# The local scores' mask on VectorE instead of TensorE, and the low part of g on GpSimd, in the chunks with attention

## Chip, cores and metric

The kernel runs on one core of one Trainium2 chip. The metric is the device time of one execution in microseconds. The kernel before took 972.03 us (median of 3 runs, 971.94 to 973.83).

## What is computed

The reference, cut to what matters. The attention adds a downsampled and a local (masked) attention; two feed-forward blocks follow.

```python
# B, H, S, D = 4, 8, 576, 64; factor = 4
mask = np.abs(pos[:, None] - pos[None, :]) < factor
scores = scale * np.matmul(q, k.transpose(0, 1, 3, 2))
scores = np.where(mask, scores, -1000000000.0)
scores = scores - np.max(scores, axis=-1, keepdims=True)
attn = np.exp(scores)
attn = attn / (np.sum(attn, axis=-1, keepdims=True) + 1e-09)
out_local = np.matmul(attn, v)
x = (out_up + out_local)            # then tokens x 512: 2304 x 512
# first block
h = x @ w_in                        # 512 -> 2048
g = h * np.cos(h)
y = g @ w_out                       # 2048 -> 512
# second block: rms norm, silu(gate) * val, 512 -> 1536 -> 512
```

## The kernel before

The 2304 tokens are worked in six chunks of 384. The first block's products are each made of three matmuls, from a high and a low part of both operands; a chunk has 16 steps of up (12 matmuls into one of three PSUM banks), and the down product of step f (9 matmuls) is issued three steps later, when both parts of g for that step are in one of the three slots of `ring`.

The attention of batch 0 runs ahead of all chunks (`Wide`). The attention of batches 1, 2 and 3 runs in pieces between the steps of chunks 0, 1 and 2 (`Narrow`), four pairs of heads in each; the tables `PE_WHERE` and `BESIDE_WHERE` give the step and half where each piece stands. Every engine runs its own program in fixed order, and semaphores tie them together.

In chunk 0 GpSimd also splits the second sixteen of the 32 weight units of the first block (two operations on 128x512 each), sums the downsampled values and multiplies the probabilities by the reciprocals of their sums. TensorE needs unit 2f for up and unit 2f+1 for down of step f.

In `local`, three matmuls of a bf16 identity with `maskb` write the mask into the bank, and ten 64x64 matmuls add the scores of the ten windows.

Of the kernel before, what the change touches and what calls it, by code (L numbers as in the profile page):

```python
# [5 lines left out]
F32 = mybir.dt.float32  # L6
F32R = mybir.dt.float32r
BF16 = mybir.dt.bfloat16
# [73 lines left out]
def attention_and_two_mlps(nc, qk, vwin, vgrp, w1, wgv, w2, rms_g, const, wsplit, out):  # L82

    def at(name, shape, dtype, offset):
        return nc.alloc_sbuf_tensor_at(name, shape, dtype, offset=offset)
# [21 lines left out]
    def keep(name, shape, dtype):  # L107
        n = math.prod(shape[1:]) * (2 if dtype == BF16 else 4)
        t = at(name, shape, dtype, small[0])
        small[0] += (n + 31) // 32 * 32  # L110
        assert small[0] <= small[1], name
        return t

    ident = keep("ident", [P, P], F32)
    identb = keep("identb", [P, P], BF16)
    maskb = keep("maskb", [P, 3, WIN], BF16)
    gcol = keep("gcol", [P, KT], F32)
    consts = keep("consts", [P, 2], F32)
    lmax = keep("lmax", [P, 2, TP], F32)
# [4 lines left out]
    ssq = keep("ssq", [P, TT], F32)  # L124
    msq = keep("msq", [P, TT], F32)
    rinv = keep("rinv", [P, TT], F32)
    mhalf = keep("mhalf", [P, TT], F32)
    ones = keep("ones", [P, 1], F32)
    spare = keep("spare", [P, 4], F32)
    unused = keep("unused", [P, 1], F32)  # L130


# [19 lines left out]
    part(xy_at + 3 * KT * THIRD * 4, xs_at)  # L152
    buffers["qk"] += buffer_of("qk_more", [P, 2, S], PAIRS - 2)
    buffers["vw"] += buffer_of("vw_more", [P, 6, P], PAIRS - 2)
    raw_const = at("raw_const", [P, P + 3 * WIN], F32, xs_at)

    xa = at("xa", [P, KT, CH], F32, slots_at)
    xb = at("xb", [P, KT, CH], F32, slots_at + KT * CH * 4)
# [33 lines left out]
    def sem(name):  # L192
        return nc.alloc_semaphore(name)
# [24 lines left out]
    group_in = [sem(f"group_in{i}") for i in range(U1 // GU)]  # L218
    const_in = sem("const_in")
    g_in = sem("g_in")  # L220
    setup = sem("setup")
    setup_dve = sem("setup_dve")
    zeroed = sem("zeroed")
# [251 lines left out]

    def pool_program(pool):
        g = nc.gpsimd
        g.memset(mhalf[:, :], -0.5).then_inc(setup, 1)
        g.memset(ones[:, :], 1.0).then_inc(setup, 1)

        g.memset(rinv[:, :], 1.0).then_inc(rinv_ready, 1)
        hold(pool, setup, 2)
# [3 lines left out]
        def value_sums(kind, b, j):  # L486

            n = PAIRS * b + j
            for s in range(2):
                vg = kind.vg[j][s]  # L490

                hold(pool, kind.vg_in[j], 32 if kind is Wide else 16 * (2 * loads(kind, b, j) - 1 + s))
                g.tensor_tensor(vg[0:QT, :, 0:2, :], vg[0:QT, :, 0:2, :], vg[0:QT, :, 2:4, :], ALU.add).then_inc(vt_ready, 1)  # L493
                hold(pool, vt_ready, 2 * n + s + 1)
                if kind is Narrow and s == 0:
                    hold(pool, pv_done, n)
                vd = kind.vd[j][:, :, :].rearrange("p (k s) d -> p k s d", s=2)[0:QT, :, s, :]
                g.tensor_tensor(vd, vg[0:QT, :, 0, :], vg[0:QT, :, 1, :], ALU.add).then_inc(vd_ready, 1)
                hold(pool, vd_ready, 2 * n + s + 1)
# [11 lines left out]
        def split_unit(slot, order, hi_here=True):  # L511

            bank, i = divmod(slot, BANK)
            raw, hi, lo = raw_of(bank, i), part_of(bank, i, 0), part_of(bank, i, 1)
            hold(pool, group_in[order // GU], 16)
            if hi_here:
                g.tensor_tensor(hi, raw, ones[:, 0:1].to_broadcast([P, 512]), ALU.mult).then_inc(unit_hi, 1)
            hold(pool, unit_hi, order + 1)
            g.tensor_tensor(lo, raw, hi.bitcast(F32), ALU.subtract).then_inc(unit_ready, 1)  # L519
            hold(pool, unit_ready, order + 1)  # L520
# [6 lines left out]
            for u in range(UP * j, UP * j + UP):  # L527
                split_unit(u, u, hi_here=False)

        def batch(b, units=(0,) * PAIRS):  # L530

            first = U_EARLY
            for j in range(PAIRS):
                value_sums(Narrow, b, j)
                normalise(Narrow, b, j, 0)
                normalise(Narrow, b, j, 1)
                for u in range(first, first + units[j]):
                    split_unit(u, u)
                first += units[j]
            scale_y(b - 1)  # L540

        def scale_y(c):

            hold(pool, ssq_ready, TT * c + TT)
            g.tensor_scalar(msq[:, :], ssq[:, :], 1.0 / DM, 1e-6, ALU.mult, ALU.add).then_inc(ms_ready, 1)
            hold(pool, ms_ready, c + 1)
            g.tensor_tensor(rinv[:, :], msq[:, :], mhalf[:, :], ALU.pow).then_inc(rinv_ready, 1)
            hold(pool, rinv_ready, c + 2)
            for t in range(TT):
                hold(pool, y_copied, TT * c + TT + t + 1)  # L550
                g.tensor_tensor(y_tile(c, t), y_tile(c, t), rinv[:, t:t + 1].to_broadcast([P, 512]), ALU.mult).then_inc(y_scaled, 1)


        batch(1, (5, 5, 5, 1))
        with pool.Fori(2, B) as b:
            batch(b)
        def gate_sum(f, step):
# [301 lines left out]
    def dve_program(dve):  # L859
# [4 lines left out]
        dve.wait_ge(const_in, 16)  # L864
        v.tensor_copy(ident[:, :], raw_const[:, 0:P]).then_inc(setup_dve, 1)
        v.tensor_copy(identb[:, :], raw_const[:, 0:P]).then_inc(setup_dve, 1)
        v.tensor_copy(maskb[:, :, :].rearrange("p a b -> p (a b)"), raw_const[:, P:P + 3 * WIN]).then_inc(setup_dve, 1)

        def down_qk(kind, b, j):

# [20 lines left out]
        def less_local_max(kind, b, j, s):  # L891

            n = PAIRS * b + j
            u = 2 * n + s
            sl = kind.sl[s].rearrange("p (t k) -> p t k", k=WIN)
            dve.wait_ge(local_scores, u + 1)
            v.tensor_reduce(lmax[:, s, :], sl, axis=AX.X, op=ALU.max).then_inc(lmax_ready, 1)
            dve.wait_ge(lmax_ready, u + 1)
            free = n - kind.lag
            if not (isinstance(free, int) and free < 0):  # L900
                dve.wait_ge(pv_done, free + 1)

            v.memset(kind.prob[j][:, s, TP, :], 0.0)
            v.tensor_tensor(kind.prob[j][:, s, 0:TP, :], sl, lmax[:, s, :].unsqueeze(2).to_broadcast([P, TP, WIN]), ALU.subtract).then_inc(diff_ready, 1)
# [133 lines left out]
        def hidden(c, attention, last=False):  # L1038

            if attention:  # L1040
                attend(c, -1, 1)
            for f in range(F1):
                w = ub[:, f % 2, :]
                dve.wait_ge(up_done, F1 * c + f + 1)
                if f >= 2:
                    dve.wait_ge(glo_ready, F1 * c + f - 1)
                v.tensor_scalar(w, HB[f % NH], 0.25, MAGIC, ALU.add, ALU.add).then_inc(angle0, 1)  # L1047
                dve.wait_ge(angle0, F1 * c + f + 1)
                v.scalar_tensor_tensor(w, w, MAGIC, HB[f % NH], ALU.subtract, ALU.subtract).then_inc(angle_ready, 1)  # L1049
                if attention:  # L1050
                    attend(c, f, 0)
                if f:
                    g_low(c, f - 1)
                dve.wait_ge(cos_ready, F1 * c + f + 1)
                v.scalar_tensor_tensor(w, HB[f % NH], 2.0 * math.pi, w, ALU.mult, ALU.mult).then_inc(g_done, 1)
                if attention:
                    attend(c, f, 1)
                if last:
                    second_mlp_begins(f)
            g_low(c, F1 - 1)  # L1060
            if attention:
                attend(c, F1, 0)
                attend(c, F1, 1)

        def copy_y(c):
            for t in range(TT):
# [1 line left out]
                v.tensor_copy(y_tile(c, t), YB[t]).then_inc(y_copied, 1)  # L1068


        v.memset(spare[:, 0:1], 0.0).then_inc(g_done, NH)
        v.memset(spare[:, 1:2], 0.0).then_inc(y_copied, TT)
        split_x(0, range(KT - 1))
        add_up(Wide, 0, PAIRS - 1)
        split_x(0, range(KT - 1, KT))
# [87 lines left out]
    def pe_program(pe):  # L1163
        t_ = nc.tensor

        def local(kind, b, j, s):

            n = PAIRS * b + j
            u = 2 * n + s
            q, k = (kind.qk[j][64 * s:64 * s + 64, a, :] for a in range(2))  # L1170
            if kind is Narrow:
                if s == 0:
                    pe.wait_ge(x_ready, n)
                else:
                    pe.wait_ge(diff_ready, u)
            elif u > 1:
                pe.wait_ge(diff_ready, u - 1)
            if s == 0:
                pe.wait_ge(kind.qk_in[j], 16 * loads(kind, b, j))
            sl = kind.sl[s]  # L1180
            t_.matmul(sl[:, 0:WIN], identb[:, :], maskb[:, 0, :], start=True, stop=False, skip_group_check=True)
            t_.matmul(sl[:, WIN:(TP - 1) * WIN].rearrange("p (t k) -> p t k", k=WIN), identb[:, :],
                      maskb[:, 1:2, :].to_broadcast([P, TP - 2, WIN]), start=False, stop=False, skip_group_check=True)
            t_.matmul(sl[:, (TP - 1) * WIN:TP * WIN], identb[:, :], maskb[:, 2, :], start=False, stop=False, skip_group_check=True)
            for w in range(NW):
                half, t = w % 2, w // 2
                ins = t_.matmul(sl[64 * half:64 * half + 64, t * WIN:t * WIN + WIN], q[:, Q0[w]:Q0[w] + WIN], k[:, K0[w]:K0[w] + WIN],  # L1187
                                start=False, stop=w >= NW - 2, skip_group_check=True)
            ins.then_inc(local_scores, 1)

        def downsampled(kind, b, j, s):
# [311 lines left out]
```

## Time and profile before

| | before |
|---|---|
| time, median of 3 | 972.03 us |
| profiled execution, span | 972.3 us |
| TensorE matmul busy | 951.9 us (98%) |
| VectorE busy | 591.2 us (61%) |
| ScalarE busy | 411.0 us (42%) |
| GpSimd busy | 308.9 us (32%) |
| chain that ended last | PE 91%, POOL 3%, DVE 2% |
| granted TensorE clock | full in all 40 slices |

The profiled execution's span of 972.3 us is within 0.3 us of the median time, so its rows can be read as those of a usual run. Busy shares are averages over the whole span; chunks 0 to 2, where the change acts, lie between about 59 and 340 us.

### The profile page before, as it was taken

To read this page: it belongs to the slowest core of one execution; us is meant where nothing else is said; L and a number is where in the kernel's file an instruction comes from. 1 tells how busy PE (TensorE), PEld (TensorE's weight loads), DVE (VectorE), ACT (ScalarE), POOL (GpSimd) and SP (SyncE) were. 2 spreads that over 40 slices of the span, in tenths; PEclk is the share of its full clock that TensorE was granted. 3 is DMA by queue.
4 is the path that set the end of the run, shared out by engine and by line. 5 is a ranking of instruction groups with operands and counts; after the bars stand their busy time and mean duration, and the time that the engine had idled before them with its cause. 6 is when DMAs were issued, how large, how long until landed. Compare 5 with 4: busy or idle time off the path is not lost.

```text
span 972.3 us, 17493 instructions
## 1 busy us (share of the span) xinstructions
PE 951.9 (98%) x6104; PEld 848.5 (87%) x6104; DVE 591.2 (61%) x1225; ACT 411.0 (42%) x889; POOL 308.9 (32%) x366
## 2 busy tenths in 40 slices
PE   7899999999999999999999999999999999999998
PEld 5678888888888899999989988899899899999997
DVE  6668777776876675675768554445644456544344
ACT  4435445544644454454544433334422234433232
POOL 5948873221422165486474220011200002000000
PEclk9999999999999999999999999999999999999999
DMA  9622211111111134354345665555565555575631
GB/s 290 219 71 99 79 54 54 54 53 54 53 55 53 50 128 150 130 195 169 140 161 185 261 210 148 152 157 159 146 217 151 152 161 162 154 227 162 163 98 65
DMA packets 66173, 132.31 MB, mean 136 GB/s; under 512 B 7088, under 2 KB 7216, under 8 KB 66096
## 3 DMA queue, kind: packets, MB, share of 16 engines
q1 hardware_dynamic: 66096, 131.27, 42.8%
q8 instruction: 50, 0.82, 0.3%
q14 instruction: 27, 0.22, 0.1%
HBM read 104.50 MB, written 26.74 MB: 135 GB/s over the span
## 4 chain that ended last, share of the span: by engine, by line
PE 91%; POOL 3%; DVE 2%; issue 1%; ACT 1%; DMA 1%; SPq 0%; POOLq 0%; ACTq 0%; DVEq 0%
PE ps L1268 28%; PE ps L1270 27%; PE ps L1269 27%; POOL W L519 2%; PE ps L1187 1%; PE ps L1204 1%; PE ps L1342 1%; PE ps L1245 1%; PE ps L1221 1%; PE ps L1237 1%; DMA qk<-qk 1%; PE ps L1224 1%; DVE xs L960 0%; POOL vg_more L493 0%; POOL prob L505 0%
## 5 line engine op out<-in xcount | busy, mean ns | idle before, releaser
L1268 PE MATMUL ps<-xo,wu 128*128 128x384 f32 x504 | 168.7, 335 | 1.5 <-DVE gate_a L1090 1.5
L1269 PE MATMUL ps<-xo,wu 128*128 128x384 f32 x504 | 169.9, 337 | 0.0
L1270 PE MATMUL ps<-xo,wu 128*128 128x384 f32 x504 | 169.4, 336 | 0.0
L1268 PE MATMUL ps<-xs,W 128*128 128x384 f32 x384 | 134.6, 350 | 0.9 <-DVE xs L960 0.9
L1270 PE MATMUL ps<-xs,W 128*128 128x384 f32 x384 | 130.5, 340 | 0.0
L1269 PE MATMUL ps<-xs,W 128*128 128x384 f32 x384 | 130.1, 339 | 0.0
L1268 PE MATMUL ps<-W,ring 128*128 128x512 f32 x288 | 116.4, 404 | 0.1
L1270 PE MATMUL ps<-W,ring 128*128 128x512 f32 x288 | 113.4, 394 | 0.0
L1269 PE MATMUL ps<-W,ring 128*128 128x512 f32 x288 | 113.2, 393 | 0.0
L751 ACT ACTIVATE ub<-ub,consts 128x384 f32<-128x384 f32 x96 | 59.1, 616 | 104.9 <-DVE ub L1049 104.2
L1268 PEld LDWEIGHTS ps<-xo,wu 128*128 128x128 f32 x504 | 94.7, 188 | 8.2 <-DVE gate_a L1090 1.8
L1269 PEld LDWEIGHTS ps<-xo,wu 128*128 128x128 f32 x504 | 94.6, 188 | 6.7
L1270 PEld LDWEIGHTS ps<-xo,wu 128*128 128x128 f32 x504 | 94.7, 188 | 0.0
L1270 PE MATMUL ps<-wo,ring 128*128 128x512 f32 x216 | 85.7, 397 | 0.0
L1269 PE MATMUL ps<-wo,ring 128*128 128x512 f32 x216 | 85.4, 395 | 0.0
L1268 PE MATMUL ps<-wo,ring 128*128 128x512 f32 x216 | 85.3, 395 | 0.1
L1047 DVE TENSOR_SCALAR ub<-ps 128x384 f32<-128x384 f32 x96 | 53.0, 552 | 49.3 <-PE ps L1270 49.2
L1095 DVE TENSOR_TENSOR val_b<-val_b,ps 128x384 f32<-128x384 f32 x36 | 20.0, 555 | 98.8 <-ACT val_b L798 98.7
L1268 PEld LDWEIGHTS ps<-xs,W 128*128 128x128 f32 x384 | 73.1, 190 | 6.3 <-issue 1.7
L1269 PEld LDWEIGHTS ps<-xs,W 128*128 128x128 f32 x384 | 73.2, 191 | 1.9
L964 DVE TENSOR_TENSOR ring<-ub,ring 128x384 fp32r<-128x384 f32 x96 | 67.1, 699 | 10.9 <-ACT ring L684 10.6
L1270 PEld LDWEIGHTS ps<-xs,W 128*128 128x128 f32 x384 | 73.1, 190 | 0.0
(132 smaller groups left out, 1730.4 us busy)
## 6 DMA issues: line engine op xcount, KB each, us to landing
wu<-wsplit SPq DMA_DIRECT2D x252, 256.0 KB, 2.8
wsplit<-wp SPq DMA_DIRECT2D x84, 256.0 KB, 2.0
W_raw<-w SPq DMA_DIRECT2D x8, 1024.0 KB, 14.6
qk<-qk SPq DMA_DIRECT2D x14, 576.0 KB, 4.2
gv<-wgv SPq DMA_DIRECT2D x12, 512.0 KB, 3.7
vw<-vwin SPq DMA_DIRECT2D x14, 384.0 KB, 3.2
out<-XY SPq DMA_DIRECT2D x18, 256.0 KB, 3.6
vg<-vgrp SPq DMA_DIRECT2D x26, 144.0 KB
```

Source lines behind the costliest of these rows:

```text
L519: g.tensor_tensor(lo, raw, hi.bitcast(F32), ALU.subtract).then_inc(unit_ready, 1)
L751: a.activation(v, v, ACT.Sin, scale=-2.0 * math.pi, bias=consts[:, 1:2]).then_inc(cos_ready, 1)
L964: v.tensor_tensor(ring[:, f % 3, 1, :], ub[:, f % 2, :], ring[:, f % 3, 0, :].bitcast(F32), ALU.subtract).then_inc(glo_ready, 1)
L1047: v.tensor_scalar(w, HB[f % NH], 0.25, MAGIC, ALU.add, ALU.add).then_inc(angle0, 1)
L1095: v.tensor_tensor(vb[:, :], vb[:, :], CB, ALU.add).then_inc(vb_ready, 1)
L1187: ins = t_.matmul(sl[64 * half:64 * half + 64, t * WIN:t * WIN + WIN], q[:, Q0[w]:Q0[w] + WIN], k[:, K0[w]:K0[w] + WIN], start=False, stop ...
L1204: ins = t_.matmul(kind.sd[s][:, t * SD:t * SD + SD], q[:, t * QT:t * QT + QT], k, start=True, stop=True)
L1221: t_.transpose(kind.pt[:, k * P:k * P + P], kind.prob[j][:, s, 2 * k:2 * k + 2, :].rearrange("p a b -> p (a b)"), ident[:, :])
L1224: ins = t_.transpose(kind.ptd[:, k * SD + t * QT:k * SD + t * QT + QT], kind.probd[j][0:QT, s, t, k * QT:k * QT + QT], ident[0:QT, 0:QT])
L1268: t_.matmul(dst, a_lo, b_hi, start=first, stop=False, skip_group_check=True)
L1269: t_.matmul(dst, a_hi, b_lo, start=False, stop=False, skip_group_check=True)
L1270: return t_.matmul(dst, a_hi, b_hi, start=False, stop=last, skip_group_check=True)
```

## The change

Four things change together.

- In `Narrow` the mask matmuls are gone from `local`, the window matmuls start their own accumulation, and VectorE adds the mask (now stored for all five tiles) to the scores in PSUM and writes the sum to `prob`; the maximum and the subtraction then read `prob`. TensorE's second `local` of a pair waits for `masked` instead of `diff_ready`.
- In `Wide` one matmul over all 320 columns writes the mask instead of three.
- In the chunks with attention, `g_low` (low part of g, 128x384) goes from VectorE to GpSimd.
- GpSimd's attention batch goes by the steps of the chunk: one `g_low` in each, the pair's work in every fourth, and in chunk 0 two weight units in each of eight chosen steps, instead of five, five, five and one after the four pairs.

```diff
     def g_low(c, f):                       # GpSimd, new
+            hold(pool, ghi_ready, F1 * c + f + 1)
+            g.tensor_tensor(ring[:, f % 3, 1, :], ub[:, f % 2, :], ring[:, f % 3, 0, :].bitcast(F32), ALU.subtract).then_inc(glo_ready, 1)
...
-        def batch(b, units=(0,) * PAIRS):
+        def batch(b, units=(0,) * (F1 + 1)):
             first = U_EARLY
-            for j in range(PAIRS):
-                value_sums(Narrow, b, j)
-                normalise(Narrow, b, j, 0)
-                normalise(Narrow, b, j, 1)
-                for u in range(first, first + units[j]):
+            for f in range(1, F1 + 1):
+                g_low(b - 1, f - 1)
+                if f % PAIRS == 1:
+                    value_sums(Narrow, b, f // PAIRS)
+                    normalise(Narrow, b, f // PAIRS, 0)
+                    normalise(Narrow, b, f // PAIRS, 1)
+                for u in range(first, first + units[f]):
                     split_unit(u, u)
-                first += units[j]
+                first += units[f]
             scale_y(b - 1)
...
-        batch(1, (5, 5, 5, 1))
+        batch(1, (0, 0, 2, 2, 2, 0, 2, 2, 2, 0, 2, 2, 0, 0, 0, 0, 0))
...
             dve.wait_ge(local_scores, u + 1)
+            if kind is Narrow:
+                dve.wait_ge(pv_done, free + 1)
+                v.tensor_tensor(kind.prob[j][:, s, 0:TP, :], sl, maskb[:, :, :], ALU.add).then_inc(masked, 1)
+                dve.wait_ge(masked, u + 1 - 2 * PAIRS)
+                sl = kind.prob[j][:, s, 0:TP, :]
             v.tensor_reduce(lmax[:, s, :], sl, axis=AX.X, op=ALU.max).then_inc(lmax_ready, 1)
...
-                if f:
+                if f and not attention:
                     g_low(c, f - 1)
...
-                    pe.wait_ge(diff_ready, u)
+                    pe.wait_ge(masked, u - 2 * PAIRS)
...
-            t_.matmul(sl[:, 0:WIN], identb[:, :], maskb[:, 0, :], start=True, stop=False, skip_group_check=True)
-            t_.matmul(sl[:, WIN:(TP - 1) * WIN].rearrange("p (t k) -> p t k", k=WIN), identb[:, :],
-                      maskb[:, 1:2, :].to_broadcast([P, TP - 2, WIN]), start=False, stop=False, skip_group_check=True)
-            t_.matmul(sl[:, (TP - 1) * WIN:TP * WIN], identb[:, :], maskb[:, 2, :], start=False, stop=False, skip_group_check=True)
+            if kind is Wide:
+                t_.matmul(sl, identb[:, :], maskb[:, :, :].rearrange("p t k -> p (t k)"), start=True, stop=False, skip_group_check=True)
             for w in range(NW):
...
-                                start=False, stop=w >= NW - 2, skip_group_check=True)
+                                start=kind is Narrow, stop=kind is Narrow or w >= NW - 2, skip_group_check=True)
```

## Rows read from the trace of the kernel before

**Rows 1.** The timeline of TensorE in chunk 0: start, length, line, operation.

```profile
85.08 0.20 PE L1181 MATMUL ps<-maskb,identb 128*128 128x64 bf16 x1
85.33 0.80 PE L1187 MATMUL ps<-qk 64*64 64x64 f32 x20
```

**Rows 2.** The timeline of GpSimd in chunk 0, from its first split weight unit.

```profile
75.96 1.24 POOL L517 TENSOR_TENSOR W<-W_raw,ones 128x512 fp32r<-128x512 f32 x1
77.27 1.29 POOL L519 TENSOR_TENSOR W<-W_raw,W 128x512 fp32r<-128x512 f32 x1
...
89.17 0.72 POOL L493 TENSOR_TENSOR vg<-vg 72x256 f32<-72x256 f32 x1
...
97.60 1.04 POOL L517 TENSOR_TENSOR W<-W_raw,ones 128x512 fp32r<-128x512 f32 x1
```

**Rows 3.** The chain that ended last: the values of two pairs, at steps 8 and 12.

```profile
102.62 0.64 PE ps L1237 x8
...
125.86 0.64 PE ps L1237 x8
```

More of the change, by code:

```diff
@@ L115, in attention_and_two_mlps @@
     identb = keep("identb", [P, P], BF16)
-    maskb = keep("maskb", [P, 3, WIN], BF16)
+    maskb = keep("maskb", [P, TP, WIN], BF16)
     gcol = keep("gcol", [P, KT], F32)
@@ L126, in attention_and_two_mlps @@
     rinv = keep("rinv", [P, TT], F32)
-    mhalf = keep("mhalf", [P, TT], F32)
-    ones = keep("ones", [P, 1], F32)
-    spare = keep("spare", [P, 4], F32)
+    fixed = keep("fixed", [P, TT + 1], F32)
+    mhalf, ones = fixed[:, 0:TT], fixed[:, TT:TT + 1]
     unused = keep("unused", [P, 1], F32)
@@ L154, in attention_and_two_mlps @@
     buffers["vw"] += buffer_of("vw_more", [P, 6, P], PAIRS - 2)
-    raw_const = at("raw_const", [P, P + 3 * WIN], F32, xs_at)
+    raw_const = at("raw_const", [P, P + TP * WIN], F32, xs_at)
     xa = at("xa", [P, KT, CH], F32, slots_at)
@@ L220, in attention_and_two_mlps @@
     g_in = sem("g_in")
+    masked = sem("masked")
     setup = sem("setup")
@@ L477, in pool_program @@
         g = nc.gpsimd
-        g.memset(mhalf[:, :], -0.5).then_inc(setup, 1)
-        g.memset(ones[:, :], 1.0).then_inc(setup, 1)
+        g.memset(mhalf, -0.5).then_inc(setup, 1)
+        g.memset(ones, 1.0).then_inc(setup, 1)
         g.memset(rinv[:, :], 1.0).then_inc(rinv_ready, 1)
@@ L516, in split_unit @@
             if hi_here:
-                g.tensor_tensor(hi, raw, ones[:, 0:1].to_broadcast([P, 512]), ALU.mult).then_inc(unit_hi, 1)
+                g.tensor_tensor(hi, raw, ones.to_broadcast([P, 512]), ALU.mult).then_inc(unit_hi, 1)
             hold(pool, unit_hi, order + 1)
@@ L528, in pool_program, with g_low @@
                 split_unit(u, u, hi_here=False)
-        def batch(b, units=(0,) * PAIRS):
+        def g_low(c, f):
+            hold(pool, ghi_ready, F1 * c + f + 1)
+            g.tensor_tensor(ring[:, f % 3, 1, :], ub[:, f % 2, :], ring[:, f % 3, 0, :].bitcast(F32), ALU.subtract).then_inc(glo_ready, 1)
+        def batch(b, units=(0,) * (F1 + 1)):
             first = U_EARLY
-            for j in range(PAIRS):
-                value_sums(Narrow, b, j)
-                normalise(Narrow, b, j, 0)
-                normalise(Narrow, b, j, 1)
-                for u in range(first, first + units[j]):
+            for f in range(1, F1 + 1):
[5 more added lines that the diff above has]
+                for u in range(first, first + units[f]):
                     split_unit(u, u)
-                first += units[j]
+                first += units[f]
             scale_y(b - 1)
@@ L546, in scale_y @@
             hold(pool, ms_ready, c + 1)
-            g.tensor_tensor(rinv[:, :], msq[:, :], mhalf[:, :], ALU.pow).then_inc(rinv_ready, 1)
+            g.tensor_tensor(rinv[:, :], msq[:, :], mhalf, ALU.pow).then_inc(rinv_ready, 1)
             hold(pool, rinv_ready, c + 2)
@@ L866, in dve_program @@
         v.tensor_copy(identb[:, :], raw_const[:, 0:P]).then_inc(setup_dve, 1)
-        v.tensor_copy(maskb[:, :, :].rearrange("p a b -> p (a b)"), raw_const[:, P:P + 3 * WIN]).then_inc(setup_dve, 1)
+        v.tensor_copy(maskb[:, :, :].rearrange("p a b -> p (a b)"), raw_const[:, P:P + TP * WIN]).then_inc(setup_dve, 1)
         def down_qk(kind, b, j):
@@ L895, in less_local_max @@
             sl = kind.sl[s].rearrange("p (t k) -> p t k", k=WIN)
+            free = n - kind.lag
             dve.wait_ge(local_scores, u + 1)
+            if kind is Narrow:
[3 more added lines that the diff above has]
+                sl = kind.prob[j][:, s, 0:TP, :]
             v.tensor_reduce(lmax[:, s, :], sl, axis=AX.X, op=ALU.max).then_inc(lmax_ready, 1)
             dve.wait_ge(lmax_ready, u + 1)
-            free = n - kind.lag
-            if not (isinstance(free, int) and free < 0):
+            if kind is Wide and not (isinstance(free, int) and free < 0):
                 dve.wait_ge(pv_done, free + 1)
@@ L1059, in hidden @@
                     second_mlp_begins(f)
-            g_low(c, F1 - 1)
             if attention:
@@ L1063, in hidden @@
                 attend(c, F1, 1)
+            else:
+                g_low(c, F1 - 1)
         def copy_y(c):
@@ L1068, in copy_y @@
                 v.tensor_copy(y_tile(c, t), YB[t]).then_inc(y_copied, 1)
-        v.memset(spare[:, 0:1], 0.0).then_inc(g_done, NH)
-        v.memset(spare[:, 1:2], 0.0).then_inc(y_copied, TT)
+        v.memset(lmax[:, 0, 0:1], 0.0).then_inc(g_done, NH)
+        v.memset(lmax[:, 0, 1:2], 0.0).then_inc(y_copied, TT)
         split_x(0, range(KT - 1))
@@ L1481 @@
     gain = inputs["moe2_rms_g"].reshape(KT, P).T
-    const = np.zeros((P, P + 3 * WIN), np.float32)
+    const = np.zeros((P, P + TP * WIN), np.float32)
     const[:, 0:P] = np.eye(P)
     i, j = np.arange(WIN)[:, None], np.arange(WIN)[None, :]
-    for n, t in enumerate((0, 1, TP - 1)):
+    for t in range(TP):
         for half in range(2):
             off = Q0[2 * t + half] - K0[2 * t + half]
-            const[WIN * half:WIN * half + WIN, P + WIN * n:P + WIN * n + WIN] = np.where(abs(i + off - j) < FACTOR, 0.0, NEG)
+            const[WIN * half:WIN * half + WIN, P + WIN * t:P + WIN * t + WIN] = np.where(abs(i + off - j) < FACTOR, 0.0, NEG)
     nc = bacc.Bacc("TRN2", target_bir_lowering=False, num_devices=1)
```

## The prediction

> TensorE is the bound in chunks 0 to 2: it waits for almost nothing there, so what it sheds comes off the end, and what stalls it is added.
>
> It sheds the mask matmuls. From the first of them to the first window matmul is 0.25 us [rows 1]; for 24 halves of pairs that is 5.9 us. VectorE has one more add per half and 48 subtractions fewer, so it is relieved, though the mask's add stands early in the chain to the exponentials; I allow 1 us for that.
>
> The price is in GpSimd's order, which now lies on TensorE's path, because down of step f needs the low part of g that GpSimd makes. In chunk 0 five weight units took 13.2 us, or 5.3 us for two, and a pair's sums and normalising 8.4 us with its wait for a load [rows 2]. A low part, three quarters as wide as a unit's 1.29 us subtraction [rows 2], should take about 1.0 us. So a step with two units costs GpSimd 6.3 us and a step with a pair 9.4 us, where TensorE's step is 5.8 us, four in 23.2 us [rows 3]. From 75.96 us, eight unit steps, two pair steps and one more low part come to about 70 us: the low part for down of step 14 is ready near 146 us. TensorE would have wanted it near 135.5 us, two steps past the values at 125.86 us less its own 2 us [rows 3]. So chunk 0 is held up by some 10 us, partly through VectorE, which may not overwrite g before its low part is made. In chunks 1 and 2 GpSimd has no units and keeps up.
>
> The sum is 972.0 - 5.9 + 1 + 10, so about 977 us.
>
> The strongest way to the other side: if the two parts of slack, TensorE's lead of three steps and shorter GpSimd operations beside a less busy VectorE, absorb chunk 0's lag, only the mask's gain is left and the time is about 967 us.
>
> I predict 977 us, between 966 and 985 us. Chances: faster by over 0.2% 0.28, within 0.2% 0.10, slower by over 0.2% 0.62.

## The result and the profile after

The changed kernel took 994.36 us (median of 4 runs, 994.07 to 995.81), the kernel before beside it 972.44 us: a ratio of 1.0223, with a 95% interval of 1.021 to 1.0235. The change makes the kernel 22 us slower.

| | before | after |
|---|---|---|
| time, median | 972.44 us | 994.36 us |
| profiled execution, span | 972.3 us | 992.5 us |
| TensorE busy | 951.9 us (98%) | 953.8 us (96%) |
| VectorE busy | 591.2 us | 576.9 us |
| GpSimd busy | 308.9 us | 352.3 us |
| chain that ended last | PE 91%, POOL 3%, DVE 2% | PE 84%, POOL 8%, DVE 3% |
| mean granted TensorE clock | 0.999 | 0.993 |

A profile's span is about 1.8 us shorter than the time of its run, in every run on record. The kernel before takes about 972.1 us in most runs and about 973.9 us in the others, and its span of 972.3 us belongs to one of the longer ones; so the two spans differ by 20.2 us where the medians differ by 22. TensorE does less work and is busy longer. That is no contradiction: a matmul at a lower clock is busy for longer, as the rows of chunk 1 below show.

The tables by stretch, first of before and then of after, have one row for each chunk with attention, cut where GpSimd takes up the norm behind the chunk. Columns: length, TensorE's busy time (instructions), granted clock, share of the DMA engines, GB/s.

```profile
59.00:155.20 96.20, 96.01 (x806) 1.00 0.23 74
155.20:248.70 93.50, 93.00 (x802) 1.00 0.18 56
248.70:342.10 93.40, 93.14 (x802) 1.00 0.19 59
```

```profile
59.00:168.20 109.20, 97.11 (x779) 0.95 0.20 67
...
168.20:265.80 97.60, 93.94 (x779) 0.98 0.17 54
...
265.80:362.30 96.50, 92.24 (x778) 1.00 0.17 57
```

Chunk 0 is 13.0 us longer, chunk 1 4.1 us, chunk 2 3.1 us: all of the 20.2 us by which the spans differ. Idle time of TensorE (length less busy) rose from 0.2 to 12.1 us in chunk 0, from 0.5 to 3.7 us and from 0.3 to 4.3 us in the other two. The clock fell to 0.95 and 0.98 in the first two.

What TensorE waited for in chunk 0, in the waits of after (line, releaser, us in total, times, longest):

```profile
PE ps L1197 <- DVE XY L891: 4.2, 2, 3.2
PE ps L1247 <- issue: 2.8, 1, 2.8
PE ps L1231 <- POOL probd L508: 2.0, 1, 2.0
PE ps L1278 <- POOL ring L532: 1.5, 1, 1.5
PE ps L1197 <- DVE prob L906: 1.0, 1, 1.0
PE ps L1214 <- ACT probd L630: 0.5, 1, 0.5
```

L1278 is down, and it waits for the low part on GpSimd (L532) for only 1.5 us. The longest wait is that of the local scores (L1197), for VectorE's sum of the attention's output (L891) of the pair before. The stop of 2.8 us ahead of the values (L1247) has no releaser in the table; it ends 0.1 us after VectorE's copy of the transposed probabilities (L946), which the values need. Both times VectorE is late because it may not overwrite g (L1058) before GpSimd has made its low part:

```profile
108.95 0.56 DVE L1058 TENSOR_SCALAR ub<-ps 128x384 f32<-128x384 f32 x1 [3.17 <-POOL ring L532]
...
111.74 1.14 DVE L891 TENSOR_TENSOR XY<-ps,od 128x116 f32 x7
112.93 1.33 PE L1197 MATMUL ps<-qk 64*64 64x64 f32 x20 [3.18 <-DVE XY L891]
...
136.12 0.56 DVE L1058 TENSOR_SCALAR ub<-ps 128x384 f32<-128x384 f32 x1 [3.54 <-POOL ring L532]
137.19 0.45 DVE L946 COPY probd<-ps 72x288 f32<-72x288 f32 x1
137.74 0.71 PE L1247 MATMUL ps<-probd,vd 72*64 72x144 f32 x8 [2.76 <-issue]
```

So most of GpSimd's lag reaches TensorE through VectorE and the attention: 8.0 of the 12.0 us in the table end with VectorE, 3.5 us with GpSimd itself.

GpSimd's timeline in the same chunk, which answers to [rows 2]: start, length, line.

```profile
74.41 1.00 POOL L532 TENSOR_TENSOR ring<-ub,ring 128x384 fp32r<-128x384 f32 x1
...
80.34 0.99 POOL L532 TENSOR_TENSOR ring<-ub,ring 128x384 fp32r<-128x384 f32 x1
...
92.41 1.01 POOL L532 TENSOR_TENSOR ring<-ub,ring 128x384 fp32r<-128x384 f32 x1
...
97.49 0.73 POOL L493 TENSOR_TENSOR vg<-vg 72x256 f32<-72x256 f32 x1 [2.58 <-DMA vg<-vgrp]
...
101.91 1.01 POOL L532 TENSOR_TENSOR ring<-ub,ring 128x384 fp32r<-128x384 f32 x1
...
140.92 1.96 POOL L532 TENSOR_TENSOR ring<-ub,ring 128x384 fp32r<-128x384 f32 x2
```

GpSimd rests between 74 and 142 us only while it waits for a load, 2.5 to 2.6 us at each pair. A step with two units takes 5.9 us (74.41 to 80.34), a step with a pair 9.5 us (92.41 to 101.91).

### The profile page after: what moved, and what is told of

The parts are those of the page before. It is cut to its first block, busy times and chain, and to the rows that moved or that the text cites. A ratio compares the mean times of both kernels' runs of the same rounds, so it can differ in the third digit from the quotient of the medians.

```text
span 992.5 us, 17429 instructions
## 1 busy us (share of the span) xinstructions
PE 953.8 (96%) x6016; PEld 846.5 (85%) x6016; DVE 576.9 (58%) x1201; ACT 410.7 (41%) x889; POOL 352.3 (35%) x414
## 4 chain that ended last, share of the span: by engine, by line
PE 84%; POOL 8%; DVE 3%; issue 2%; DMA 1%; ACT 1%; POOLq 0%; DVEq 0%; SPq 0%; ACTq 0%
PE ps L1278 26%; PE ps L1280 26%; PE ps L1279 26%; POOL W L519 2%; PE ps L1197 1%; PE ps L1214 1%; POOL prob L505 1%; PE ps L1352 1%; DMA vg<-vgrp 1%; POOL probd L508 1%; PE ps L1255 1%; POOL ring L532 1%; PE ps L1231 1%; PE ps L1247 1%; POOL vg L493 1%
## 5 line engine op out<-in xcount | busy, mean ns | idle before, releaser
L1278 PE MATMUL ps<-xo,wu 128*128 128x384 f32 x504 | 168.6, 335 | 1.5 <-DVE gate_a L1102 1.5
L1278 PE MATMUL ps<-xs,W 128*128 128x384 f32 x384 | 134.3, 350 | 0.4 <-DVE xs L971 0.4
L1278 PE MATMUL ps<-W,ring 128*128 128x512 f32 x288 | 117.3, 407 | 6.4 <-POOL ring L532 6.4
L1278 PEld LDWEIGHTS ps<-xo,wu 128*128 128x128 f32 x504 | 94.6, 188 | 8.3 <-DVE gate_a L1102 1.8
L1058 DVE TENSOR_SCALAR ub<-ps 128x384 f32<-128x384 f32 x96 | 53.1, 553 | 70.5 <-PE ps L1280 47.9
L1278 PE MATMUL ps<-wo,ring 128*128 128x512 f32 x216 | 85.3, 395 | 0.1
L1278 PEld LDWEIGHTS ps<-xs,W 128*128 128x128 f32 x384 | 73.0, 190 | 5.8 <-issue 1.7
L1278 PEld LDWEIGHTS ps<-W,ring 128*128 128x128 f32 x288 | 54.6, 190 | 19.2 <-issue 9.9
```

What stands on the lines that cost most here:

```text
L1278: t_.matmul(dst, a_lo, b_hi, start=first, stop=False, skip_group_check=True)
```

## Why chunks 1 and 2 are longer, read from the trace

There GpSimd has no units and is idle for most of the time. Its timeline and TensorE's at the start of chunk 1:

```profile
174.58 1.02 POOL L532 TENSOR_TENSOR ring<-ub,ring 128x384 fp32r<-128x384 f32 x1 [2.11 <-ACT ring L690]
...
179.85 0.73 POOL L493 TENSOR_TENSOR vg<-vg 72x256 f32<-72x256 f32 x1 [2.83 <-DMA vg<-vgrp]
...
184.24 0.66 POOL L508 TENSOR_TENSOR probd<-probd,recip 72x288 f32<-72x288 f32 x1 [0.18 <-POOL prob L505]
...
185.24 1.96 POOL L532 TENSOR_TENSOR ring<-ub,ring 128x384 fp32r<-128x384 f32 x2 [0.34 <-POOL probd L508]
186.33 0.56 DVE L1058 TENSOR_SCALAR ub<-ps 128x384 f32<-128x384 f32 x1 [1.92 <-POOL ring L532]
186.38 0.47 PE L1278 MATMUL ps<-W,ring 128*128 128x512 f32 x1 [2.46 <-POOL ring L532]
...
187.15 0.39 PE L1278 MATMUL ps<-W,ring 128*128 128x512 f32 x1
187.38 0.55 PE L1279 MATMUL ps<-W,ring 128*128 128x512 f32 x1
...
188.59 0.63 PE L1279 MATMUL ps<-W,ring 128*128 128x512 f32 x1
189.01 0.63 PE L1280 MATMUL ps<-W,ring 128*128 128x512 f32 x1
```

The first three steps of a chunk have no down, so TensorE passes through them quickly. GpSimd makes the low part of step 0 at 174.58 us, as soon as the high part is there, and is then held by the first half's sums, by the wait for the second half's load and by both normalisings. Only then comes the low part of step 1, at 185.24 (the row x2 holds steps 1 and 2), and down of that step waits 2.46 us for it. Chunk 2 has the same wait, 2.5 us.

The last rows show what can come on top of a wait. The matmuls of down start 0.23 us apart at 187.15 and 0.42 us apart at 188.59. The granted clock was 0.83 between 181 and 191 us. So part of this stretch ran at the lower level of 1.2 GHz, after TensorE had waited 0.9, 0.3 and 2.5 us within ten microseconds. In chunk 0 the stretch from 109.9 to 120 us has 0.66, around the wait of 3.2 us. But in chunk 2 TensorE waited 1.4, 0.4 and 2.5 us at the same three places, and there the clock stayed full (1.00 from 276 to 284 us and from 284 to 294 us). The Trainium skill (Advanced Engine Details and Errata, Clock Domains) says that TensorE's clock is gated to 1.2 GHz when it idles, and that a power limiter throttles it. Chunks 0 and 1 agree with the first, since the clock fell where TensorE had waited; chunk 2 shows that such waits do not always bring the fall, and no run tells the two causes apart.

## The experiments

All were timed in turns with the kernel before, on the same chip within each group. Its median was 972.24, 972.48 and 972.55 us in the three groups.

### The two halves apart

`mask_alone`: the mask on VectorE; the low part back on VectorE, GpSimd's order as before.

```diff
-        def g_low(c, f):            # GpSimd
-                if f and not attention:
+                if f:
                     g_low(c, f - 1)     # VectorE
...
-        batch(1, (0, 0, 2, 2, 2, 0, 2, 2, 2, 0, 2, 2, 0, 0, 0, 0, 0))
+        batch(1, (5, 5, 5, 1))
```

> The mask on VectorE, with the low part of g back on VectorE and GpSimd's order as before. Theory A (the whole loss is GpSimd's: the low parts it makes late hold up TensorE and VectorE): this is faster than the kernel before. The profiles give the size: from the start of chunk 1's values at step 5 to the chunk's end TensorE needed 0.9 us less after the change for six halves of pairs, 0.16 us each, so 24 of them give 3.8 us and I expect 968 to 969 us. Theory B (the mask's add at the head of the chain to the exponentials costs more than the matmuls give back; the waits of TensorE for the downsampled exponentials grew to 0.9 and 1.4 us in chunks 1 and 2): 972 us or more, and a third or more of the 22 us stays.

It took 975.51 us, ratio 1.0038 (1.0024 to 1.0052): slower than before, not faster. Theory A as stated fell. B had forecast 7 us or more of the loss to stay; 3.3 us stayed, and B's reason was not the main one. TensorE's waits in chunks 1 and 2:

```profile
PE ps L1207 <- DVE qkd L876: 4.1, 2, 2.1
PE ps L1207 <- ACT probd L624: 2.7, 2, 1.3
```

The larger one is for VectorE's first operation of the loop's next turn (L876), and VectorE's timeline shows that it was late without waiting for any semaphore ("issue"):

```profile
150.89 2.13 DVE L1073 COPY XY<-ps 128x512 f32 x3 [1.67 <-ACT ub L774]
...
155.64 1.35 DVE L876 TENSOR_REDUCE qkd<-qk 128x288 f32<-128x1152 f32 x1 [2.62 <-issue]
```

Neither the kernel before nor the changed one has this stop. The bodies of VectorE's loop differ in length. Against the kernel before, this kernel's has 8 adds and 8 waits more, 16 instructions in all; the changed kernel's has these 16 too, but 16 subtractions and their 16 waits fewer.

`glow_alone`: the low part on GpSimd in the new order, the mask on TensorE.

```diff
-                dve.wait_ge(pv_done, free + 1)
-                v.tensor_tensor(kind.prob[j][:, s, 0:TP, :], sl, maskb[:, :, :], ALU.add).then_inc(masked, 1)
...
-                    pe.wait_ge(masked, u - 2 * PAIRS)
+                    pe.wait_ge(diff_ready, u)
...
+            # the three mask matmuls, as before
```

> The low part of g on GpSimd in the new order, with the mask on TensorE as before. Theory A: the loss of the changed kernel and the mask's 4 us on top: 996 to 999 us. Theory B: clearly less than the changed kernel, below 990 us, since the longer chain on VectorE is gone.

995.8 us, ratio 1.0236 (1.0219 to 1.0253). The move of the low part alone carries the whole loss; the mask's move takes about 1 us off it, which lies within the intervals, and not the 4 us that theory A had added.

### GpSimd's order, and its amount

`early`: the changed kernel with another order at a pair.

```diff
             for f in range(1, F1 + 1):
-                g_low(b - 1, f - 1)
                 if f % PAIRS == 1:
-                    value_sums(Narrow, b, f // PAIRS)
-                    normalise(Narrow, b, f // PAIRS, 0)
-                    normalise(Narrow, b, f // PAIRS, 1)
+                    j = f // PAIRS
+                    # the low part stands between the two halves' sums
+                    value_sums(Narrow, b, j, lambda: g_low(b - 1, f - 1))
+                    normalise(Narrow, b, j, 0)
+                    g_low(b - 1, f)
+                    normalise(Narrow, b, j, 1)
+                elif f % PAIRS != 2:
+                    g_low(b - 1, f - 1)
```

> The changed kernel with GpSimd's order altered only at a pair: the first half's value sums stand ahead of the low part of g, which fills the wait for the second half's load, and the next low part stands between the two normalisings and not behind both. Nothing is computed less. Theory A1 (in chunks 1 and 2 the loss is the low part for step 1, made at 185.2 us behind the load's wait of 2.8 us and both normalisings): chunks 1 and 2 get back 3 us or more each, and chunk 0 gets back the filled gaps of 1 us each at steps 5 and 9, together 7 to 10 us: 984 to 987 us. Rival (the start of these chunks is lost to the mask's add ahead of the exponentials): within 2 us of the changed kernel, 992 us or more.

984.02 us, ratio 1.0117 (1.01 to 1.0134): 10.3 us come back by order alone, the upper end of what A1 expected. By chunks it came otherwise than expected: 2.6, 4.7 and 1.6 us in the profiles, where A1 had 3 us or more for each of chunks 1 and 2. By chunk, from this kernel's table by stretch:

```profile
59.00:165.60 106.60, 96.02 (x781) 0.97 0.20 66
165.60:258.50 92.90, 91.94 (x779) 1.00 0.18 56
258.50:353.40 94.90, 93.40 (x778) 0.98 0.18 58
```

Chunk 1 (92.9 us) is now shorter than before the change (93.5 us). Chunk 2 has the same work in the same order and is 2.0 us longer. It has one wait of 1.4 us where chunk 1 has one of 1.0 us, and behind it the clock was 0.84 over 10.6 us, while chunk 1 ran at full clock. So 0.4 us more of waiting went with 2 us of time; that it brought the lower clock is not shown.

`act_hi`: the changed kernel with the high parts of chunk 0's 16 units on ScalarE.

```diff
-                    split_unit(u, u)                    # GpSimd: two operations
+                    split_unit(u, u, hi_here=False)     # GpSimd: one
...
+        cosines(0, True, highs=(0, 2, 2, 2, 0, 2, 2, 2, 0, 2, 2, 0, 0, 0, 0, 0))
+        split_x(1, True)
+        squares(0)
-        with act.Fori(0, ACH) as c:
+        with act.Fori(1, ACH) as c:
```

> The changed kernel with the high parts of the 16 weight units of chunk 0 made on ScalarE, two behind the sine of each of eight steps, so that GpSimd has 16 operations of 1.04 us fewer in chunk 0 (17 us); chunk 0 of ScalarE's program stands outside its loop. Theory A2 (GpSimd's sum of work is what holds chunk 0 up, 13 us): chunk 0 gets back 10 us or more, 982 to 985 us; about 8 us stay in chunks 1 and 2. Rival (chunk 0's loss is the order and the chain of waits among the engines, as in chunks 1 and 2, and not GpSimd's sum): it gets back 5 us at most, 989 us or more.

981.0 us, ratio 1.008 (1.0064 to 1.0097): 13.4 us come back, a little more than expected. The table by stretch:

```profile
59.00:154.00 95.00, 92.02 (x778) 1.00 0.23 77
154.00:251.60 97.60, 93.89 (x779) 0.98 0.17 54
251.60:349.50 97.90, 93.86 (x778) 0.98 0.17 56
```

Chunk 0 went from 109.2 to 95.0 us, as short as before the change, and chunks 1 and 2 stayed slow. So GpSimd's amount of work held up chunk 0, with at most 2.6 us for its order, and its order the other two. This edit also takes ScalarE's chunk 0 out of its loop, for which no run is a control.

`act_hi_early`: both remedies.

> The changed kernel with both remedies: the high parts of chunk 0's units on ScalarE, and GpSimd's value sums ahead of the low part at a pair with the next low part between the normalisings. Theory A (GpSimd's late low parts, in chunk 0 by its sum of work and in chunks 1 and 2 by its order, are the cause, with the clock that falls after TensorE's waits): the gains add, 981.0 less 3 to 7 us for chunks 1 and 2, and 0 to 1 in chunk 0: 973 to 977 us. Rival (both remedies act on the same loss): 979 us or more.

972.05 us, ratio 0.9997 (0.9988 to 1.0006): all of the loss is gone; theory A had expected 973 to 977 us. The two remedies alone gave 10.3 and 13.4 us, 23.7 us together; both at once gave 22.3 us, so they add but for 1.4 us. No wait for a low part is longer than 0.2 us. The rival fell.

`combo`: as that, and one of TensorE's pieces of a chunk's first pair half a step later.

```diff
-    PE_WHERE = (((1, 0), (2, 0), (3, 0), (4, 0), (4, 1), (5, 0)),
+    PE_WHERE = (((1, 0), (2, 0), (3, 1), (4, 0), (4, 1), (5, 0)),
```

> As the kernel with both remedies, and TensorE's second downsampled scores of the first pair of each chunk stand behind down of step 3 and not ahead of it. They waited 0.5, 1.0 and 1.4 us for ScalarE's exponentials there, and in one chunk of the kernel with the pair order alone the clock was at 0.84 for 10 us behind it. If those waits are what is left, this takes another 3 to 5 us off: 969 to 972 us. If the scores wait as long in the new place, nothing changes.

971.43 us, ratio 0.9993 (0.9984 to 1.0002). The waits for ScalarE (2.9 us) are gone, but down of step 0 now waits 2.6 us for GpSimd in three places: the wait has moved. The expected 3 to 5 us did not come: against the kernel with both remedies it is 0.6 us, within the intervals.

### The mask

`nomask`: the kernel before without the mask's matmuls in batches 1 to 3, so that the local softmax of these batches is not masked.

```diff
+            if kind is Wide:
                 t_.matmul(sl[:, 0:WIN], identb[:, :], maskb[:, 0, :], start=True, stop=False, skip_group_check=True)
...
-                                start=False, stop=w >= NW - 2, skip_group_check=True)
+                                start=kind is Narrow, stop=kind is Narrow or w >= NW - 2, skip_group_check=True)
```

> The kernel before with the mask left out of the local scores of batches 1 to 3 (its matmuls gone from TensorE, nothing in their place on VectorE), so that it prices what the matmuls cost TensorE. By the distance of 0.25 us from the first mask matmul to the first window matmul, 24 times: 5.9 us, 966 us. By what the changed kernel gained in its undisturbed stretches (0.16 us each): 3.8 us, 968.4 us.

969.35 us, ratio 0.9967 (0.9955 to 0.9979): 3.1 us, nearer to the 3.8 than to the 5.9. The traces show why. The last matmul ahead of the scores and the first window matmul, first of before and then of this kernel:

```profile
84.85 0.39 PE L1270 MATMUL ps<-W,ring 128*128 128x512 f32 x1
...
85.33 0.80 PE L1187 MATMUL ps<-qk 64*64 64x64 f32 x20
```

```profile
82.90 0.39 PE L1271 MATMUL ps<-W,ring 128*128 128x512 f32 x1
83.22 0.45 PE L1188 MATMUL ps<-qk 64*64 64x64 f32 x8
```

The distance is 0.48 us with the mask and 0.32 us without it, and 0.42 and 0.27 us where up stands ahead. A half thus sheds 0.15 to 0.16 us, 24 halves 3.7 us. TensorE's waits for the downsampled exponentials grew from 0.8 to 1.4 us, which leaves the 3.1.

`mask_unrolled`: `mask_alone` with VectorE's chunks written out. `before_unrolled`: the same edit in the kernel before.

```diff
-        with dve.Fori(0, ACH) as c:
+        for c in range(ACH):
             hidden(c, True)
```

> The kernel with only the mask moved to VectorE, its three chunks with attention written out one after another in VectorE's program and not in a loop; the work is the same. Theory C (with both the mask's adds and the low parts in its loop VectorE stops 2.6 us at each of the two returns of the loop, in which it waits for no semaphore, and TensorE waits 2.1 us of each): the stops vanish, 4 to 5 us come back, 970 to 972 us. Rival (the loss is in the mask's add ahead of the exponentials): 974 us or more.

> The kernel before with VectorE's three chunks with attention written out and not in a loop, the control for the kernel with only the mask moved and no loop. The kernel before has no stop at the loop's return, so no change is expected: 972 to 973 us. If writing out is itself worth 1 us or more, the mask on VectorE is worth nothing.

970.70 us, ratio 0.9982 (0.9973 to 0.9991), and 971.65 us, ratio 0.9989 (0.998 to 0.9998). VectorE's stop is gone (no row shows a wait for "issue"), and some 5 us with it; the control shows that about 1 us of them comes from writing out as such. This kernel's rows:

```profile
150.87 2.13 DVE L1073 COPY XY<-ps 128x512 f32<-128x512 f32 x3 [1.68 <-ACT ub L774]
152.92 1.34 DVE L876 TENSOR_REDUCE qkd<-qk 128x288 f32<-128x1152 f32 x1
```

The two were timed in different groups. By the ratios the mask on VectorE is worth 0.07% against its control, 0.7 us (1.0 us by the medians), with intervals of 0.09% on either side: not clear of noise. TensorE's waits for the exponentials were 3.0 us in the profile, against 0.3 us in the control and 0.8 us in the kernel before.

`before_padded`: the kernel before with one tiny operation more in each step of VectorE's loop.

```diff
                 if attention:
                     attend(c, f, 0)
+                    v.memset(spare[:, 2:3], 0.0)
```

> The kernel before with one memset of a single column more in each of the 16 steps of VectorE's loop over the chunks with attention, which gives its loop as many operations more as the kernel with only the mask moved has. Theory C (a longer loop body makes VectorE stop at the loop's return): two stops of about 2.6 us appear ahead of the first sum of q and k of a chunk, TensorE waits about 2 us for each, 975 to 977 us. Rival (the stop in the kernel with only the mask moved comes from what the mask's adds wait for): no stop, within 1 us of the kernel before.

978.01 us, ratio 1.005 (1.0036 to 1.0064), 1 us above what theory C expected, with the stop in VectorE's timeline:

```profile
151.77 2.13 DVE L1069 COPY XY<-ps 128x512 f32 x3 [1.68 <-ACT ub L774]
156.42 1.35 DVE L876 TENSOR_REDUCE qkd<-qk 128x288 f32<-128x1152 f32 x1 [2.52 <-issue]
```

Sixteen memsets of one column in the loop's body bring the stop into a kernel that had none. TensorE waited 3.6 us for it in two places, and in the 10 us from 155 us its clock was 0.83.

`mask_unrolled_late`: `mask_unrolled` with the shift of `combo`.

> Only the mask on VectorE, its chunks written out, and TensorE's second downsampled scores of a chunk's first pair behind down of step 3. The waits there were 3.0 us in all in the kernel without this shift. If they go, 967 to 969 us; if down of step 3 then waits for something else, 970 us or more.

971.41 us, ratio 0.9985 (0.9976 to 0.9994): no gain. The waits for ScalarE went, and down of step 0 waits 2.7 us for VectorE's low part instead. Pulled from either side, the start of a chunk has about 3 us of wait.

No version with the mask in it beats the kernel before by more than `mask_unrolled`'s 0.18%.

## Why the prediction was right about the direction and wrong about the size

The forecast was 977 us, within 966 to 985; it was 994.36 us, against 972.44 us for the kernel before. The main cause of the measured loss is the move of the low part of g to GpSimd. With that move alone, the mask left on TensorE, the kernel took 995.8 us. With GpSimd relieved of the 16 high parts in chunk 0 and its order mended at each pair, the changed kernel took 972.05 us, against 972.48 us for the kernel before.

**GpSimd as the bound of chunk 0: right, and near in size.** The forecast had 6.3 us for a step with two weight units, 9.4 us for one with a pair, the low part of step 11 ready near 146 us, and some 10 us of delay. Measured: 5.9 us, 9.5 us, 141.9 us, and 12.1 us of idle TensorE, with the chunk 13.0 us longer. So the direction was right for the reason given. That the low part came earlier and the lag still cost more fits what the forecast only named in passing: VectorE may not overwrite g before its low part is made. It waited up to 3.5 us for one and ran late with the attention, and 8.0 us of TensorE's waits in the chunk, the longest of 3.2 us among them, were for VectorE's attention work; only 1.5 us were for a low part itself. With the high parts on ScalarE chunk 0 fell from 109.2 to 95.0 us.

**Chunks 1 and 2 "keep up": the step that failed first.** The forecast took GpSimd's sum of work for the whole question, and in these chunks the sum is small. It did not ask when the first low parts of a chunk are made. Steps 0 to 2 have no down and pass quickly, while GpSimd stands behind a load (2.8 us) and two normalisings; the low part of step 1 comes 2.5 us late, in both chunks. They became 4.1 and 3.1 us longer, where the forecast had them 3.3 us shorter together, by two thirds of the mask's net gain: 10.5 of the 17 us by which the forecast was too low. With only the order at a pair altered, no work taken away, the kernel took 984.02 us, and chunk 1 92.9 us instead of 97.6.

**TensorE's clock: the term that was left out.** The forecast priced a wait at its own length. The mean granted clock fell from 0.999 to 0.993; 0.7% of 992.5 us less 0.1% of 972.3 us is about 6 us. TensorE's program is the same in the kernel with only the mask moved; there it was busy for 946.3 us at a mean clock of 0.999, here for 953.8 us at 0.993. After the 2.5 us wait in chunk 1 the matmuls of down came every 0.42 us and not every 0.23 us. What exactly brings the fall is open. With the order at a pair altered, a chunk with 1.0 us of wait kept the full clock and took 92.9 us, and an equal one with 1.4 us of wait had a clock of 0.84 for 10.6 us behind it and took 94.9 us. But in the changed kernel chunk 2 waited 1.4, 0.4 and 2.5 us, no less than chunk 1, and kept the full clock. Of five executions of the kernel with only the mask moved, four at a mean clock of 0.996 to 0.999 took 974.89 to 975.65 us and one at 0.993 took 978.38 us: the clock also differs from one execution to the next. No kernel changed the clock alone.

**The mask's gain: mis-sized.** The forecast took the 0.25 us from the first mask matmul to the first window matmul, 24 times, for 5.9 us (6.0 by these figures). With the mask matmuls simply left out the kernel took 969.35 us, so they are worth 3.1 us. Not all of that distance is theirs: the window matmuls start 0.42 to 0.48 us behind the matmul ahead of them with the mask between, and 0.27 to 0.32 us without it. That is 0.15 to 0.16 us a half, or 3.7 us; and TensorE's waits for the exponentials grew by 0.6 us.

**The mask on VectorE "1 us": probably too low as well.** With VectorE's loop written out, the mask's move gave 970.70 us against 971.65 us for its control, 0.7 us by the ratios to the kernel before and not clear of noise. So some 2 of the 3.1 us are spent. The likely reason, not shown by a run, is that the add lengthens the way to the exponentials: TensorE's waits for them were 3.0 us in that profile, 0.3 us in the control's and 0.8 us in the kernel before.

**The other side, 967 us.** The forecast's way there was that slack absorbs GpSimd's lag in chunk 0. It did not: TensorE idled there for 12.1 us.

Together, in the profiles: of the 20.2 us by which the spans differ, 19.1 us are more idle time of TensorE in the three chunks. The other 1.1 us are more busy time there, in which the mask matmuls are gone and the lower clock has come in.

A theory of mine fell on the way. I held that the mask on VectorE by itself must help. By itself, in the loop, it made the kernel slower: 975.51 us against 972.24 us. VectorE stopped for 2.5 to 2.6 us at each return of its loop, which was longer by 16 instructions; with the loop written out the kernel took 970.70 us.

## What to carry to other kernels

Before moving an operation to an idle engine, lay its new deadline beside that engine's program order, at the start of each stage too: 32% busy says nothing about what stands ahead of the operation when it is due. If a wait for a load or a block of other work stands there, change the order first; here that alone gave back 10 of 22 us. Where the bound is TensorE, a wait can cost more than its length: look at the clock of the stretch behind it. Where an engine does not wait for the moved operation itself, ask who else may not go on before it is done; here VectorE, and through it the attention. And price an operation that is to be left out by the distance between its neighbours with and without it, not by its own place in the timeline.

## What the runs showed of the hardware that was not expected

**A loop's return can cost an engine 2.5 us.** VectorE stopped for 2.5 to 2.6 us at each return of its loop when the body had 16 instructions more than in the kernel before. It stopped so in two kernels, one in which these were the mask's adds and their waits (975.51 us) and one in which they were one-column memsets (978.01 us). It had no such stop in the kernel before, nor in the changed kernel, whose body is 16 instructions shorter, nor when the first of the two was written out (970.70 us). The Trainium skill (Runtime: NRT & Kernel Launch, Instruction fetch mechanics) says that a taken branch whose target lies outside the two pages of instructions held forces a fetch before execution goes on. The traces agree with this, since the stop has no semaphore behind it and comes with a longer body and goes with the return; the fetch itself is not seen in them, and the length from which the stop begins was not looked for.

**GpSimd's subtractions.** In chunk 0 of the changed kernel one on 128x384 took 1.00 us (mean of 16; all 48 lay between 0.99 and 1.03 us) and one on 128x512 1.30 us (mean of 16; 1.26 to 1.55 us), beside a busy VectorE.
